# Coefficients by products along the head dimension only within blocks of 8 tokens, with a further matmul level for 16-blocks

### What does this kernel compute?

```python
batch, n_heads, seq, head_dim = (4, 8, 768, 48)
for t in range(S):
    kt, vt, rt, wt = (k[:, :, t], v[:, :, t], r[:, :, t], w[:, :, t])
    cur = np.einsum('bhd,bhe->bhde', u[None] * kt, vt)
    y[:, :, t] = np.einsum('bhd,bhde->bhe', rt, state + cur)
    state = wt[:, :, :, None] * state + np.einsum('bhd,bhe->bhde', kt, vt)
...
x = attn_out.transpose(0, 2, 1, 3).reshape(B * S, H * D)
h = x @ w_in;  g = np.where(h > 0, h, np.exp(np.minimum(h, 0)) - 1);  x = g @ w_out   # 384 -> 2048 -> 384
h = x @ w_in2; g = h / (1 + np.exp(-h));                              return g @ w_out2
```

### What does the change do?

Blocks handled by elementwise products shrink from 16 to 8 tokens: products 3 and 4 (the 8x8 squares of a 16-block), rescale 2 and their two sums go, three products per half remain. `scale` keeps a copy of r and k at level 3 in a new buffer e8, whose other halves stay zero; `multiply` has 16 more matmuls (32 stationary columns, 16 moving) that form the 8x8 squares of two 16-blocks at once; `slot0` has 8 more small copies ahead of the old ones, which overwrite what the new ones put outside the squares. `load_diag` has 16 transfers of 8x8 blocks in place of 8 of 16x16. The slots of the remaining products, rescales and sums are laid out anew.

```diff
@@ -88,11 +91,11 @@
         nat = sb("nat", [128, 3, SUB, HD])
         u_nat = sb("u_nat", [128, HD])
         tot2 = sb("tot2", [128, NSUB, HD])
-        tot4 = sb("tot4", [128, NSUB // 2, HD])
         prod = sb("prod", [128, 2, 1536])
-        coef = sb("coef", [128, SUB, SUB])
+        coef = sb("coef", [128, SUB // BLK, BLK, BLK])
         rkw = sb("rkw", [128, 2, 3, PAIRS, C])
         e_rk = sb("e_rk", [128, 2, 3, 2, PAIRS, C // 2])
+        e8 = sb("e8", [128, 2, 2, PAIRS, C])
         totals = sb("totals", [128, TOTALS])
         tot_c = sb("tot_c", [128, 2, PAIRS])
         v_sb = sb("v_sb", [128, 2, PAIRS, VW])
@@ -183,15 +186,15 @@
                 ready(BATCH * PAIRS // 2 + 2 * (bt + 1), "s_updated")
 
             def store_coef(half):
-                ready(5 * (half + 1), "red_done")
+                ready(SUMS * (half + 1), "red_done")
                 sp.dma_start(c_d[half], coef[:]).then_inc(S["c_stored"], 16)
 
             def load_diag(bt, half, par):
 
                 ready(16 * (half + 1), "c_stored")
-                for n in range(NSUB):
-                    lo = n * SUB
-                    sp.dma_start(a_sb[lo:lo + SUB, par, :, lo:lo + SUB],
+                for n in range(NBLK):
+                    lo = n * BLK
+                    sp.dma_start(a_sb[lo:lo + BLK, par, :, lo:lo + BLK],
                                  c_d[half, par, :, n].rearrange("h j i -> j h i")).then_inc(S[f"diag_loaded{par}"], 16)
 
             def batch(i, b):
@@ -265,8 +268,7 @@
             sp.dma_start(nat1_w, nat_d[1, :, 2]).then_inc(S["nat1_loaded"], 16)
             load_dt(1, pair_layout(0, 1), 1)
             load_v(1, 1)
-            sp.wait_ge(S["prod_own"], 3)
-            ready(5, "prod_ready")
+            ready(SUMS, "prod_ready")
             sp.dma_start(nat[:], nat_d[2]).then_inc(S["nat_loaded"], 16)
             store_coef(0)
             load_diag(0, 0, 0)
@@ -303,7 +305,7 @@
         def product(eng, ops, half, par, n, done="prod_ready", count=1):
 
             nr, nk, _ = natural_layout(half)
-            need(eng, S["red_done"], 5 * half + n - 1)
+            need(eng, S["red_done"], SUMS * half + n - 1)
             p = prod[:, (par + n) % 2]
             if n == 0:
                 if is_tile(half, 1):
@@ -320,27 +322,20 @@
                 eng.wait_ge(S["pool_chain"], half + 1)
                 last = ops.tensor_tensor(diag, diag, nk, ALU.mult)
             elif n == 1:
-                eng.wait_ge(S["nat_scaled"], 3 * half + 1)
+                eng.wait_ge(S["nat_scaled"], 2 * half + 1)
                 p = p[:, 0:768].rearrange("p (j m i d) -> p j m i d", j=2, m=4, i=2)
                 r4 = nr.rearrange("p (m h) d -> p m h d", h=4)
                 k4 = nk.rearrange("p (m h) d -> p m h d", h=4)
                 for j in range(2):
                     last = ops.tensor_tensor(p[:, j], r4[:, :, 2:4],
                                                    k4[:, :, j:j + 1].broadcast_to([128, 4, 2, HD]), ALU.mult)
-            elif n == 2:
-                eng.wait_ge(S["nat_scaled"], 3 * half + 2)
+            else:
+                eng.wait_ge(S["nat_scaled"], 2 * half + 2)
                 p = p.rearrange("p (m j i d) -> p m j i d", m=2, j=4, i=4)
                 for m in range(2):
                     last = ops.tensor_tensor(
                         p[:, m], nr[:, 8 * m + 4:8 * m + 8].unsqueeze(1).broadcast_to([128, 4, 4, HD]),
                         nk[:, 8 * m:8 * m + 4].unsqueeze(2).broadcast_to([128, 4, 4, HD]), ALU.mult)
-            else:
-                j = 4 * (n - 3)
-                eng.wait_ge(S["nat_scaled"], 3 * half + 3)
-                last = ops.tensor_tensor(
-                    p.rearrange("p (j i d) -> p j i d", j=4, i=8),
-                    nr[:, 8:16].unsqueeze(1).broadcast_to([128, 4, 8, HD]),
-                    nk[:, j:j + 4].unsqueeze(2).broadcast_to([128, 4, 8, HD]), ALU.mult)
             last.then_inc(S[done], count)
 
         def rescale(eng, ops, half, n, own=False):
@@ -402,9 +398,7 @@
             product(pool, nc.gpsimd, 0, 0, 0)
             for k in range(EARLY):
                 low_weight(k)
-            product(pool, nc.gpsimd, 0, 0, 4, count=4)
             product(pool, nc.gpsimd, 1, 1, 0)
-            rescale(pool, nc.gpsimd, 1, 0)
             for b in range(BATCH):
                 for s in range(4):
                     slot(0, b, s)
@@ -436,20 +430,19 @@
                     return nc.vector.tensor_reduce(dst, src, AX.X, ALU.add)
 
                 if n == 0:
-                    add(flat[:, 0:SUB * SUB:SUB + 1], p[:, 0:SUB * HD].rearrange("p (t d) -> p t d", d=HD))
-                    ins = add(flat[:, 1:SUB * SUB:2 * (SUB + 1)],
-                              p[:, SUB * HD:SUB * HD + NSUB * HD].rearrange("p (m d) -> p m d", d=HD))
+                    add(flat[:, :, 0:BLK * BLK:BLK + 1],
+                        p[:, 0:SUB * HD].rearrange("p (g t d) -> p g t d", g=2, d=HD))
+                    ins = add(flat[:, :, 1:BLK * BLK:2 * (BLK + 1)],
+                              p[:, SUB * HD:SUB * HD + NSUB * HD].rearrange("p (g m d) -> p g m d", g=2, d=HD))
                 elif n == 1:
                     q = p[:, 0:768].rearrange("p (j m i d) -> p j m i d", j=2, m=4, i=2)
                     for m in range(4):
-                        ins = add(coef[:, 4 * m:4 * m + 2, 4 * m + 2:4 * m + 4], q[:, :, m])
-                elif n == 2:
+                        lo = 4 * (m % 2)
+                        ins = add(coef[:, m // 2, lo:lo + 2, lo + 2:lo + 4], q[:, :, m])
+                else:
                     q = p.rearrange("p (m j i d) -> p m j i d", m=2, j=4, i=4)
                     for m in range(2):
-                        ins = add(coef[:, 8 * m:8 * m + 4, 8 * m + 4:8 * m + 8], q[:, m])
-                else:
-                    j = 4 * (n - 3)
-                    ins = add(coef[:, j:j + 4, 8:16], p.rearrange("p (j i d) -> p j i d", j=4, i=8))
+                        ins = add(coef[:, m, 0:4, 4:8], q[:, m])
                 ins.then_inc(S["red_done"], 1)
 
             def totals_of(n):
@@ -481,9 +474,12 @@
                 whole = buffer[0:ROWS, 0]
                 rk = bass.AP(whole.tensor, whole.offset + h,
                              [[whole.ap[0][0], ROWS], [PAIRS * C - h, 2], [2 * h, n], [1, h]])
+                if lv == 3:
+                    if isinstance(bt, int) and 2 <= bt < BATCH + 2:
+                        dve.wait_ge(S["levels_done"], 2 * (bt - 1))
+                    kept = e8[0:ROWS, par].rearrange("p x q (m two h) -> p x (q m) two h", two=2, h=h)[:, :, :, 0]
+                    nc.vector.tensor_copy(kept, rk)
                 if lv >= 4:
-                    if lv == 4 and isinstance(bt, int) and 2 <= bt < BATCH + 2:
-                        dve.wait_ge(S["levels_done"], 2 * (bt - 1))
                     nc.vector.tensor_copy(e_rk[0:ROWS, par, 6 - lv].rearrange("p x q (m h) -> p x (q m) h", h=h), rk)
                 swapped = t.rearrange("p a b -> p b a").unsqueeze(3).broadcast_to([ROWS, 2, n, h])
                 nc.vector.tensor_tensor(rk, rk, swapped, ALU.mult).then_inc(S["dt_chain"], 1)
@@ -582,16 +578,16 @@
             for lv in range(4):
                 scale(0, pair_layout(0, 0), 0, 0, lv)
             dve.wait_ge(S["zeroed"], 2)
-            for n in range(5):
-                own = n in (1, 2, 3)
-                if own:
+            for n in range(SUMS):
+                if n == 1:
                     product(dve, nc.vector, 0, 0, n, done="prod_own")
-                if n < 3:
-                    rescale(dve, nc.vector, 0, n, own)
-                total(0, n, 0, own)
+                elif n == 2:
+                    product(dve, nc.vector, 0, 0, n, count=2)
+                if n < 2:
+                    rescale(dve, nc.vector, 0, n, n == 1)
+                total(0, n, 0, n > 0)
             for lv in range(4, 7):
                 scale(0, pair_layout(0, 0), 0, 0, lv)
-            total(1, 0, 1)
             for lv in range(3):
                 scale(1, pair_layout(0, 1), 0, 1, lv)
             for b in range(BATCH):
@@ -611,8 +607,8 @@
             double(1, 0, 3)
             low_g(0, 1)
             update(1, 0, 3)
-            sums(1, 0, 2)
-            sums(1, 0, 3)
+            for s in range(4):
+                sums(1, 0, s)
             layers(dve, ffn)
 
 
@@ -627,6 +623,14 @@
                 need(act, S["y_done"], gr - 3)
                 ps = a_ps[:, :, 0:2 * C].rearrange("p a (q t) -> p a q t", t=C)
                 dst = a_sb[:, par, 4 * j:4 * j + 4].rearrange("p (q a) t -> p a q t", a=2)
+                for x in range(4):
+                    lo = 32 * x
+                    for g in range(2):
+                        rows = slice(lo, lo + 2 * BLK * g + BLK)
+                        cols = slice(lo + 2 * BLK * g + BLK, lo + 2 * BLK * g + 2 * BLK)
+                        ins = nc.scalar.copy(dst[rows, :, :, cols], ps[rows, :, :, lo + BLK * g:lo + BLK * g + BLK])
```

(48 more changed lines are left out.)

### What did one profiled run look like?

How to read it: one execution, slowest core, us unless ns; L and a number is a source line. 1 busy time by engine, 2 the same in 40 slices (tenths; PEclk the granted TensorE clock), 3 DMA queues, 4 the chain that set the end, 5 groups by cost and what they waited for, 6 DMA issues and landing times.

```text
span 1103.4 us, 19955 instructions
## 1 busy us (share of the span) xinstructions
PE 957.4 (87%) x7328; PEld 766.1 (69%) x7328; DVE 673.8 (61%) x1058; ACT 447.7 (41%) x1013; POOL 373.5 (34%) x230
## 2 busy tenths in 40 slices
PE   0153488889898988989899999999999999999998
PEld 0032366667676676767677888888888888888887
DVE  7999687888787869776876343433334343343433
ACT  2032244545354444534455454644333333332322
POOL 8758397583655446463720000243000000000000
PEclk9999988899899989999999999999999999999999
DMA  8323333433233424152432130241101001010000
GB/s 242 92 46 73 101 108 75 137 75 113 43 87 71 122 47 125 44 121 47 107 70 47 28 128 1 67 120 44 58 1 57 0 0 57 0 57 0 29 1 29
DMA packets 63532, 73.54 MB, mean 67 GB/s; under 512 B 31840, under 2 KB 46560, under 8 KB 62048
## 3 DMA queue, kind: packets, MB, share of 16 engines
q1 hardware_dynamic: 49744, 60.97, 21.0%
q10 hardware_dynamic: 13712, 11.50, 3.7%
HBM read 56.71 MB, written 15.73 MB: 66 GB/s over the span
## 4 chain that ended last, share of the span: by engine, by line
PE 65%; DVE 21%; issue 6%; DMA 4%; ACT 1%; POOL 1%; SPq 0%; DVEq 0%; ACTq 0%; POOLq 0%
PE acc_ps L864 11%; PE acc_ps L866 10%; PE acc_ps L868 10%; PE h_ps L846 10%; PE h_ps L847 10%; PE h_ps L848 10%; DVE rkw L489 8%; DVE totals L477 4%; DVE coef L436 3%; DMA rkw<-dt_dram 3%; PE a_ps L788 2%; DVE e_rk L487 1%; DVE h_ps L542 1%; DVE state L498 1%; DVE g_lo L552 1%
## 5 line engine op out<-in xcount | busy, mean ns | idle before, releaser
L846 PE MATMUL h_ps<-x_hi,win_hi 128*128 128x512 f32 x576 | 229.1, 398 | 19.5 <-DVE g_lo L552 9.3
L552 DVE TENSOR_TENSOR g_lo<-h_ps,g_hi 128x512 fp32r<-128x512 f32 x192 | 132.2, 688 | 184.2 <-ACT g_hi L711 184.1
L864 PE MATMUL acc_ps<-g_hi,wout_hi 128*128 128x512 f32 x576 | 240.3, 417 | 1.1 <-DVE ys L580 1.1
L866 PE MATMUL acc_ps<-g_lo,wout_hi 128*128 128x512 f32 x576 | 231.1, 401 | 0.0
L868 PE MATMUL acc_ps<-g_hi,wout_lo 128*128 128x512 f32 x576 | 230.4, 400 | 0.0
L847 PE MATMUL h_ps<-x_lo,win_hi 128*128 128x512 f32 x576 | 226.9, 394 | 0.0
L848 PE MATMUL h_ps<-x_hi,win_lo 128*128 128x512 f32 x576 | 226.7, 394 | 0.0
L711 ACT CAST g_hi<-h_ps 128x512 fp32r<-128x512 f32 x192 | 112.7, 587 | 275.1 <-PE acc_ps L868 233.2
L846 PEld LDWEIGHTS h_ps<-x_hi,win_hi 128*128 128x128 f32 x576 | 110.3, 191 | 48.1 <-issue 17.4
L489 DVE TENSOR_TENSOR rkw<-rkw,totals 112x512 f32<-112x512 f32 x138 | 141.9, 1028 | 0.0
L545 DVE TENSOR_TENSOR h_ps<-h_ps,g 128x512 f32<-128x512 f32 x96 | 67.1, 699 | 109.3 <-ACT g L702 109.3
(11 more groups left out here) (83 smaller groups left out, 1021.5 us busy)
## 6 DMA issues: line engine op xcount, KB each, us to landing
rkw<-dt_dram SPq DMA_DIRECT2D x46, 288.0 KB, 5.0
nat<-nat_dram SPq DMA_DIRECT2D x10, 1152.0 KB, 5.5
stage<-wt_dram SPq DMA_DIRECT2D x20, 384.0 KB, 3.3
v_sb<-v_dram SPq DMA_DIRECT2D x24, 192.0 KB, 5.3
stage<-wt_dram ACTq DMA_DIRECT2D x12, 384.0 KB, 4.7
x_dram<-yt ACTq DMA_DIRECT2D x96, 48.0 KB, 1.7
z_dram<-ys SPq DMA_DIRECT2D x6, 768.0 KB, 3.9
xn<-z_dram SPq DMA_DIRECT2D x6, 768.0 KB, 5.3
```

What stands on the lines that cost most here:

```text
L552: nc.vector.tensor_tensor(g_lo[:, f % 2], h_ps[f % 2][:], g_hi[:, f % 2].bitcast(F32), ALU.subtract).then_inc(S["g_lo_ready"], 1)
L846: nc.tensor.matmul(h_ps[f % 2][:], win_hi[:, p, c, cols], x_hi[:, c], start=(c == 0), stop=False)
L864: nc.tensor.matmul(acc_ps[m][:], wout_hi[:, f // 2, f % 2, cols], g_hi[:, f % 2], start=(f == 0), stop=False)
L866: nc.tensor.matmul(acc_ps[m][:], wout_hi[:, f // 2, f % 2, cols], g_lo[:, f % 2], start=False, stop=False)
```

### How long did it take before?

| | before |
|---|---|
| time, median of 3 | 1107.5 us |
| the profiled execution: its time / its span | 1105.58 us / 1103.4 us |
| busy over the span: PE / DVE / ACT / POOL | 957.4 / 673.8 / 447.7 / 373.5 us |
| 50 to 100 us: PE / DVE busy | 19.83 / 50.00 us |
| 350 to 400 us: PE / DVE / ACT / POOL busy, granted clock | 44.29 / 38.27 / 23.21 / 27.00 us, 0.93 |
| 400 to 450 us: PE / DVE / ACT / POOL busy, granted clock | 46.81 / 40.13 / 24.40 / 27.19 us, 0.97 |
| 700 to 1103 us: PE busy, granted clock | 400.13 of 403 us, 1.00 |
| L868, one matmul of 512 columns, mean over the run | 400 ns |
| L633, smallest copy to a_sb (ACT), 165 to 600 us | 132 of 203 ns |

### Did it help?

Run time went down by 2.6%.

| | before | after |
|---|---|---|
| time, median | 1106.55 us (1105.29 to 1108.46, 4 runs) | 1078.93 us (1075.11 to 1080.07, 4 runs) |
| the profiled execution: its time / its span | 1105.58 / 1103.4 us | 1075.11 / 1073.3 us |

The ratio is 0.9743, with a 95% interval of 0.9714 to 0.9772: faster by 2.6%. The profiled execution of after is the fastest of its four, so differences of single traces can be 3 or 4 us off those of the medians.

The account below looks back on a forecast made before the run. VectorE was taken to bound the kernel until about 165 us, then TensorE, held up by VectorE, to 590 us. The terms 1107.5 - 15 + 2 gave about 1094 us, range 1074 to 1113 us.

Parts of the forecast that it names:

- The first stretch, 15 us less: Until about 165 us, where VectorE bounds the kernel: work leaves its chain, the prelude was put at 15 us less.
- The piece that was counted one by one: First half's chain: third rescale, DVE's own product, 4.91 us wait, 1.75 us sum and sum before; some 9 us removed.
- The price of the new matmuls: TensorE, 165 to 590 us: 16 more products take about 0.8 us a group, 32 us over 40 groups.
- Half of the new work falls into waits, 18 us: TensorE, 165 to 590 us: part of the new products falls into remaining waits for VectorE; 18 us of waits absorbed.
- the second stretch: 165 to 590 us, tiles 1 to 5: 32 us added, 18 absorbed, 12 regained by clock, 2 us more.
- Some clock comes back: TensorE, 165 to 590 us: shorter waits for VectorE keep the clock up more, 12 us regained.
- VectorE's removed sums: VectorE: later halves lose two sums of 1.75 us each; 3.5 us a half shed, 2.7 us net of copies.
- that queue as a risk: Strongest way to slower: SyncE's longer queue limits the prelude's gain to 10 us, TensorE carries 32 us in full; 1129 us.
- New copies of 0.41 us: VectorE, prelude: new copies for level 8, 0.41 us a batch, give back about 2 us.
- ScalarE's new copies fit: ScalarE, 165 to 590 us: eight new copies of about 0.2 us fit before the values are read.

### Why was the prediction wrong?

The direction was right, the sizes were not: 13.5 us of gain were forecast, 27.6 us measured. The time of 1078.9 us lies in the range given, 1074 to 1113 us, but the gain is twice the one forecast. **The main cause of the measured outcome** is that the work taken away (one rescale, two products and two sums per half) is worth 43.6 us by itself, measured with that removal alone and nothing in its place (1063.3 us), while the whole new level costs only about 21 us (20.7 us when added to the kernel before with nothing removed, 1124.5 us). New slots for the remaining work add some 4 to 7 us (1083.3 us with the old ones).

The forecast had two parts: 15 us less up to about 165 us, and from there 2 us more. In the traces, whose gain is 30.1 us, the same matmul of the first layer starts at 165.96 us before and at 140.31 us after. So the first part gave 25.7 us and the second 4.4 us, where 2 us were to be lost.

- **The first stretch, 15 us less: the step that failed most, with GpSimd's load as the term that was missing.** GpSimd's work appeared in the prediction only where VectorE waits for it; how long VectorE's own instructions last was left as it was. But with 86 of GpSimd's 112 us put back as products that nobody reads and VectorE never waits for, that same matmul starts 11.3 us later, about the 10.7 us that the forecast lacked. Up to the first matmul of the first layer, VectorE's busy time rose from 87.1 to 96.6 us without one instruction more, and that stretch by 8.4 us. The piece that was counted one by one, the first half's third rescale, product, wait and sum, gave 7 us (coefficients complete at 33.28 us instead of 40.23 us), not the some 9 us of the count, which also took away the sum of the product before; that sum stays.
- **The price of the new matmuls: failed.** The prediction took 0.8 us for 16 more products in each of 40 groups, 32 us in all, by scaling the 1.39 us of the 28 old ones. That row was the wrong one twice. It stands at a granted clock of 0.50; at the higher clock the same 28 take 0.94 us up to the next matmul. And the old group holds products that stream 64 and 32 columns, where the new ones stream 16. In the traces the 16 new ones add 0.30 us at the higher clock and 0.38 us at the lower, 12 to 15 us for 40 groups. Issuing them twice cost 15.3 to 17.8 us in all, more time at the lower clock included. With 16 us in place of 32 the prediction's own sum would give 1078 us, but that is luck: two other terms miss, one each way.
- **Half of the new work falls into waits, 18 us: wrong.** The doubled matmuls cost their full time, and the level added to the old kernel costs as much as behind the removal. In the second stretch TensorE's idle time fell by 5 us (38.5 to 33.2 us). Its wait for VectorE ahead of the transposes shrank from 27.7 to 19.0 us, but because of the removal and not of the new matmuls: it is 15.5 us with the removal alone and 28.4 us with the new level alone. A price 17 to 20 us too high and waits 13 us too high largely cancel in the forecast of this stretch.
- **Some clock comes back: right.** The mean granted clock rose from 0.95 to 1.00 in tile 1 and to 0.97 in tiles 2 and 3, and from 0.90 to 0.91 in tile 0. One minus the clock times the length of the tile gives about 13, 5, 5 and 5 us lost there before and 11, 0, 3 and 3 us after: about 11 us back, near the 12 us forecast. The Trainium skill, page "TensorE: Matmul & The Clock Gate", describes in its Part 1 a gate with these two levels, the lower one after idling. The traces agree with it: behind an idle TensorE the matmuls of 512 columns last 0.63 us, later 0.40 us.
- **VectorE's removed sums: over-rated as such.** The sums alone, put back on scratch, cost 2.2 to 5.3 us for 41.8 us of work, and nothing up to the first matmul of the first layer. Two of them lie in a stretch where everything waits for SyncE's queue, two where VectorE would wait anyway, and two take the place of a copy that GpSimd lengthens. The prediction had named that queue as a risk, and it is on the chain now: the store of the coefficients, sixteen loads of 5.55 us in all and the loads behind them fill 69 to 83 us. With the removal alone, which keeps eight loads, that chain runs over VectorE instead and its first tile begins 4 us earlier (103.1 us against 107.2 us); how much of the 4 us is the queue's was not measured.
- **New copies of 0.41 us: under-priced.** That row was of a copy with no GpSimd beside it. In tiles 1 to 3 the 12 new copies took 1063 ns on average, one of them 2.12 us. All 24 took about 21 us of VectorE's time, not 10 us.
- **ScalarE's new copies fit: right.** ScalarE is 46% busy; eight copies take 1.05 us, and in tiles 0 to 3 TensorE waited 3.1 us for its copies in all, against 2.0 us before.

**What stays open.** GpSimd's products and VectorE's sums, both put back on scratch, bring back 19.0 to 21.8 us (1097.9 us) of the 43.6. The rest lies in what they do not copy: the last 26 of GpSimd's 112 us, the first half's chain, some 7 us by the two traces, waits between the two engines for real products, and the different places of the work. This was not split further.

### What carries over to other kernels?

Price a new matmul by rows of its own shape and of the clock at which most of its kind run, from the start of the group to the start of the next matmul, and not by the mean of a group that streams more columns. When elementwise work leaves GpSimd, read how VectorE's instructions with two SBUF inputs and its copies stretch beside it: here most of GpSimd's old load cost 11.3 us of the first 165 us, where VectorE was seen waiting for GpSimd for 1.6 us. And run removal and addition apart: here a 2.6% gain was 43.6 us less 21, which neither time alone shows. Whether fewer, larger loads of the coefficients would make the addition cheaper was not tested.

### What did the runs show that was not expected?

- A VectorE copy of 112x512 took 2.12 us when it began together with a GpSimd product of 1.84 us, and 0.41 us alone. A totals product of 112x32 took 2047 ns on average before the first layer in the old kernel and 501 ns in the changed one.
- Six sums of 1.75 us on VectorE made the stretch up to the first layer no longer: with them it took 107.1 us, without them 107.2 us.
- Sixteen fp32 matmuls with 48 rows, 32 stationary and 16 moving columns added 0.30 us at the higher clock and 0.38 us at the lower, 19 and 24 ns each, where the 28 of the older levels (16 to 64 columns) took 0.94 and 1.32 us, 34 and 47 ns each.
- Sixteen DMA issues on SyncE's queue took 5.5 to 8.1 us in the changed kernel, eight issues for twice as many bytes 3.6 to 5.1 us in the old one: the time goes more with the number of issues than with the bytes.
